# Keys and queries turned raw, with their high and low parts moved into place by DMA, twelve maxima a head instead of fifteen, and seven of nine low parts on GpSimd

### Which function is being tuned?

```python
def _attn_ref(q, k, v):                     # each (4, 8, 1152, 64), fp32
    q_pool = q.reshape(B, H, S // 2, 2, D).mean(axis=3)
    scores = scale * np.matmul(q_pool, k.transpose(0, 1, 3, 2))
    scores = scores - np.max(scores, axis=-1, keepdims=True)
    attn = np.exp(scores)
    attn = attn / (np.sum(attn, axis=-1, keepdims=True) + 1e-09)
    return np.matmul(attn, v)
...
    x = attn_out.transpose(0, 2, 1, 3).reshape(B * S, H * D)      # (2304, 512)
    h = x @ w_in                                                   # w_in (512, 1024)
    solu = h * softmax(h)
    ln = (solu - mu) / np.sqrt(var + 1e-06) * g_ln
    return ln @ w_out                                              # w_out (1024, 512)
```

### What was edited?

The keys are no longer split before they are turned, nor are the pooled queries: TensorE turns the raw fp32 tiles, two tiles of 64 columns in one 128 x 128 transpose, five transposes a head for keys and five a pair of heads for queries. ScalarE rounds the turned block into the high part; VectorE subtracts it from the same PSUM bank to make the low part (`low_k`, `low_q`). Eleven DMAs (five of keys a head, six of queries a pair) build the score operands from them. GpSimd keeps the pooling of the queries and the rounding of the values; VectorE makes the values' low part (`low_v`). The maxima come from 64-row operands in 12 blocks a head, of up to 512 columns. GpSimd makes the low parts of seven tiles and VectorE of two, with rings of four and two buffers where they were two and four. The first weights of the projections, which were issued behind the last maxima, are issued three steps before the end of the attention. The lists of a step are reordered on every engine; the bound on the values moves from the bank of the weighed values into the bank of the turns. Guards for heads outside the range are left out below.

```diff
+    BLOCK_TILES = [0, 2, 4, 6, 7]
+    NB = len(BLOCK_TILES)
+    PLACES = [0, 2, 4, 6, 1, 3, 5, 7, 8]
+    EVEN = KT // 2
+    TURNS = [(0, 3), (3, NB)]
+    NT = len(TURNS)
+    MAXIMA = 2 * QT + 2
+    POOL_LO = [1, 2, 4, 5, 6, 7, 8]
     DVE_LO = [t for t in range(KT) if t not in POOL_LO]
-    DRING, PRING = 4, 2
+    DRING, PRING = 2, 4
...
+            def move_keys(m):
+                r = m.j % 2
+                if m.within(2, HEADS):
+                    sp.wait_ge(scored, m.count(lambda h: KT * (h - 1)))
+                evens, odds = slice(0, EVEN * P), slice(EVEN * P, KT * P)
+                sp.wait_ge(k_high_done, m.count(lambda h: NT * (h + 1)))
+                sp.dma_start(kT[0:D, r, :, evens].bitcast(fp32),
+                             k_high[0:D, r, evens].bitcast(fp32).unsqueeze(1).to_broadcast([D, 2, EVEN * P])
+                             ).then_inc(k_moved[r], 16)
+                sp.dma_start(kT[D:P, r, 0, odds].bitcast(fp32), k_high[D:P, r, :].bitcast(fp32)).then_inc(k_moved[r], 16)
+                sp.dma_start(kT[0:D, r, 1, odds].bitcast(fp32), k_high[D:P, r, :].bitcast(fp32)).then_inc(k_moved[r], 16)
+                sp.wait_ge(k_low_done, m.count(lambda h: NT * (h + 1)))
+                sp.dma_start(kT[D:P, r, 0, evens].bitcast(fp32), k_low[0:D, r, evens].bitcast(fp32)).then_inc(k_moved[r], 16)
+                sp.dma_start(kT[0:D, r, 0, odds].bitcast(fp32), k_low[D:P, r, :].bitcast(fp32)).then_inc(k_moved[r], 16)
+            def move_queries(m):
+                s, half = m.j % UH, EVEN * HALF
+                if m.within(UH, HEADS):
+                    sp.wait_ge(scored, m.count(lambda h: KT * (h - 2)))
+                sp.wait_ge(q_high_done, m.count(lambda h: NT * (h // 2 + 1)))
+                for rows in (slice(0, D), slice(D, P)):
+                    sp.dma_start(qT_high[rows, s:s + 2, 0:half].bitcast(fp32),
+                                 q_high[0:D, :, 0:half].bitcast(fp32)).then_inc(q_high_moved[s // 2], 16)
+                    sp.dma_start(qT_high[rows, s:s + 2, half:SQ].bitcast(fp32),
+                                 q_high[D:P, :, :].bitcast(fp32)).then_inc(q_high_moved[s // 2], 16)
+                sp.wait_ge(q_low_done, m.count(lambda h: NT * (h // 2 + 1)))
+                sp.dma_start(qT_low[0:D, s:s + 2, 0:half].bitcast(fp32),
+                             q_low[0:D, :, 0:half].bitcast(fp32)).then_inc(q_low_moved[s // 2], 16)
+                sp.dma_start(qT_low[0:D, s:s + 2, half:SQ].bitcast(fp32),
+                             q_low[D:P, :, :].bitcast(fp32)).then_inc(q_low_moved[s // 2], 16)
...
+                if isinstance(n.i, int) and n.j == HEADS - 3:
+                    sp.dma_start(w_in_raw[:, :, :], w_in.rearrange("(t p) f -> p t f", p=P)).then_inc(w_loaded, 16)
+                    sp.dma_start(g_sb[:, :], g_ln.rearrange("(t p) -> p t", p=P),
+                                 allow_slow_non_contiguous=True).then_inc(w_loaded, 16)
+                if n.j % 2 == 0:
+                    load_queries(n + 4)
+                move_keys(n + 1)
+                if n.j % 2 == 0:
+                    move_queries(n + 2)
+                load_values(n + 2)
+                move_maxima(n + 1)
+                load_keys(n + 3)
+            steps(sp, load, -4, UH, HEADS - UH, HEADS + 1, UH)
...
+            def pool_q(m):
+                pool.wait_ge(q_loaded, m.count(lambda h: 16 * (h // 2 + 1)))
                 if m.within(2, HEADS):
+                    pool.wait_ge(q_turned, m.count(lambda h: NT * (h // 2)))
+                nc.gpsimd.tensor_tensor(q_sum[:, :].rearrange("p (t d) -> p t d", d=D), q_raw[:, :, 0, :],
+                                        q_raw[:, :, 1, :], ALU.add).then_inc(q_pooled, 1)
+            def round_v(m):
                 r, scale = m.j % 2, v_scale[:, m.j % UH:m.j % UH + 1]
                 pool.wait_ge(v_scale_ready, m.count(lambda h: h + 1))
                 if m.within(2, HEADS):
                     pool.wait_ge(pv_done, m.count(lambda h: QT * (h - 1)))
                 pool.sem_inc(pool_pass, 1)
+                nc.gpsimd.tensor_scalar(v_parts[:, r, :, D:2 * D], v_raw[:, r], scale, 1.0,
+                                        ALU.mult, ALU.mult).then_inc(v_rounded, 1)
...
             def step(n):
+                low_part(n - 1, 1)
+                low_part(n - 1, 2)
                 low_part(n - 1, 3)
+                low_part(n - 1, 4)
+                if n.j % 2 == 1:
+                    pool_q(n + 3)
+                low_part(n - 1, 5)
+                low_part(n - 1, 6)
+                round_v(n)
+                low_part(n, 0)
                 begin_projections(n, 1)
-                split_v(n)
-                split_k(n + 3)
-                low_part(n, 0)
-                low_part(n, 1)
-                if n.j % 2 == 1:
-                    split_q(n + 3)
                 begin_projections(n + 1, 0)
-                low_part(n, 2)
                 begin_projections(n, 2)
             attention(pool, step)
...
-                r, cols = m.j % 2, slice(c * CW, (c + 1) * CW)
-                act.wait_ge(k_turned, m.count(lambda h: NCH * h + c + 1))
-                if m.within(2, HEADS):
-                    act.wait_ge(scored, m.count(lambda h: KT * (h - 2) + (c + 1) * CH))
-                nc.scalar.activation(kT_both[:, r, cols], tr_ps[:, 0:CW], ACT.Copy).then_inc(k_placed, 1)
+                r, cols = m.j % 2, block_columns(c)
+                act.wait_ge(k_turned, m.count(lambda h: NT * h + c + 1))
+                if c == 0 and m.within(2, HEADS):
+                    act.wait_ge(smax_scored, m.count(lambda h: MAXIMA * (h - 1)))
+                    act.wait_ge(k_moved[r], m.count(lambda h: 80 * (h // 2)))
+                nc.scalar.activation(k_high[:, r, cols], tr_ps[:, 0:cols.stop - cols.start],
+                                     ACT.Copy).then_inc(k_high_done, 1)
...
+                turned, cols = turned_queries(c)
+                act.wait_ge(q_turned, m.count(lambda h: NT * (h // 2) + c + 1))
+                if c == 0 and m.within(2, HEADS):
+                    act.wait_ge(q_high_moved[(m.j // 2 - 1) % 2], m.count(lambda h: 64 * ((h // 2 + 1) // 2)))
+                nc.scalar.activation(by_block(q_high[:, :, cols]), turned, ACT.Copy).then_inc(q_high_done, 1)
...
+            def low_k(m, c):
+                r, cols = m.j % 2, block_columns(c)
+                dve.wait_ge(k_high_done, m.count(lambda h: NT * h + c + 1))
+                nc.vector.tensor_tensor(k_low[:, r, cols], tr_ps[:, 0:cols.stop - cols.start],
+                                        k_high[:, r, cols].bitcast(fp32), ALU.subtract).then_inc(k_low_done, 1)
+            def low_q(m, c):
+                turned, cols = turned_queries(c)
+                dve.wait_ge(q_high_done, m.count(lambda h: NT * (h // 2) + c + 1))
+                if c == 0 and m.within(2, HEADS):
+                    dve.wait_ge(q_low_moved[(m.j // 2 - 1) % 2], m.count(lambda h: 32 * ((h // 2 + 1) // 2)))
+                nc.vector.tensor_tensor(by_block(q_low[:, :, cols]), turned,
+                                        by_block(q_high[:, :, cols]).bitcast(fp32),
+                                        ALU.subtract).then_inc(q_low_done, 1)
             def reduce_scores(m, o):
-                c, j = o // QT, o % QT
-                rows = P if j < FULL else HALF
-                dve.wait_ge(smax_scored, m.count(lambda h: NCH * QT * h + o + 1))
-                nc.vector.reduce_max(chunk_max[0:rows, m.j % 2, j, c:c + 1],
-                                     smax_ps[(NCH * QT * m.j + o) % 2][0:rows, 0:CW], AX.X).then_inc(smax_reduced, 1)
+                r, bank = m.j % 2, smax_ps[o % 2]
+                dve.wait_ge(smax_scored, m.count(lambda h: MAXIMA * h + o + 1))
+                if o < 2 * FULL:
+                    found, scores = chunk_max[:, r, o // 2, o % 2:o % 2 + 1], bank[:, 0:EVEN * P]
+                elif o == 2 * FULL:
+                    found = chunk_max[:, r, 0:FULL, 2]
+                    scores = bank[:, 0:FULL * P].rearrange("p (j c) -> p j c", c=P)
+                else:
+                    c = o - 2 * FULL - 1
+                    found, scores = chunk_max[0:HALF, r, FULL, c:c + 1], bank[0:HALF, 0:EVEN * P if c < 2 else P]
+                nc.vector.reduce_max(found, scores, AX.X).then_inc(smax_reduced, 1)
...
+            def low_v(m):
+                r = m.j % 2
+                dve.wait_ge(v_rounded, m.count(lambda h: h + 1))
+                nc.vector.scalar_tensor_tensor(v_parts[:, r, :, 0:D], v_raw[:, r], v_scale[:, m.j % UH:m.j % UH + 1],
+                                               v_parts[:, r, :, D:2 * D], ALU.mult, ALU.subtract).then_inc(v_split, 1)
...
-                low_part(n - 1, 8)
+                if n.j % 2 == 0:
+                    low_q(n + 2, 1)
+                reduce_scores(n + 1, 7)
                 begin_projections(n, 5)
                 begin_projections(n, 4)
-                reduce_scores(n + 1, 7)
```

(179 more changed lines are left out.)

216 lines of the change are left out of this document (70 added, 146 removed).

### Where does the old version spend its time?

The page is one execution under the profiler, slowest core; times in us unless marked ns, Lnnn a source line. Parts: engine busy times, 40 slices in busy tenths (PEclk is TensorE's granted clock), DMA queues, the critical chain, the costliest instruction groups (busy, mean ns, idle before and its releaser), DMA issues.

```text
span 788.0 us, 21264 instructions
## 1 busy us (share of the span) xinstructions
PE 704.4 (89%) x7496; PEld 604.4 (77%) x7496; DVE 605.7 (77%) x1106; ACT 492.4 (62%) x892; POOL 433.8 (55%) x375
## 2 busy tenths in 40 slices
PE   3889898889999989999899899958899999999996
PEld 2568787877878878878788787857788888888885
DVE  5688988889889889898898998857756565655552
ACT  3388788877887888878878888754423222232321
POOL 2577978779788797797887977634010100100000
PEclk9999999999999999999999999987999999999998
DMA  4332233222432243223322322231110101001011
GB/s 150 90 106 64 77 88 108 81 60 75 113 82 75 60 105 105 60 75 92 103 75 60 101 64 47 47 108 48 62 27 15 27 13 27 21 19 27 13 27 27
DMA packets 41796, 51.68 MB, mean 66 GB/s; under 512 B 24672, under 2 KB 24672, under 8 KB 41760
## 3 DMA queue, kind: packets, MB, share of 16 engines
q1 hardware_dynamic: 41760, 51.18, 24.9%
HBM read 32.51 MB, written 4.72 MB: 47 GB/s over the span
## 4 chain that ended last, share of the span: by engine, by line
PE 58%; DVE 19%; issue 13%; DMA 4%; ACT 3%; SPq 2%; DVEq 1%; ACTq 0%; POOLq 0%; POOL 0%
PE h_ps L978 12%; PE y_ps L1099 11%; DVE chunk_max L675 9%; PE smax_ps L903 8%; PE st_ps L923 6%; PE st_ps L924 5%; DVE p_low L696 5%; PE pv_ps L946 4%; PE pv_ps L948 3%; PE pv_ps L947 3%; PE zt_ps L1079 2%; SPq L295 2%; DMA qT_low<-neg_max 1%; ACT qT_high L518 1%; PE tr_ps L883 1%
## 5 line engine op out<-in xcount | busy, mean ns | idle before, releaser
L675 DVE TENSOR_REDUCE chunk_max<-smax_ps 128x1 f32<-128x384 f32 (+1 forms) x480 | 248.1, 547 | 50.5 <-PE smax_ps L903 48.3
L531 ACT ACTIVATE p_high<-st_ps 128x576 f16<-128x576 f32 x288 | 190.8, 663 | 85.1 <-PE st_ps L924 82.0
L424 POOL TENSOR_TENSOR p_low<-p_pool,p_high 128x576 f16<-128x576 f32 x128 | 187.4, 1469 | 92.5 <-ACT p_pool L551 92.2
L903 PE MATMUL smax_ps<-kT_both,qT_high 128*128 128x384 f32 (+1 forms) x480 | 169.6, 386 | 28.6 <-DVE chunk_max L675 21.6
L923 PE MATMUL st_ps<-qT_high,kT_both 128*128 128x288 f32 x576 | 182.0, 327 | 4.9 <-DMA qT_low<-neg_max 3.6
L946 PE MATMUL pv_ps<-v_parts,p_high 128*128 128x65 f16 x1440 | 165.3, 196 | 16.5 <-DVE p_low L696 16.5
L696 DVE TENSOR_TENSOR p_low<-p_dve,p_high 128x576 f16<-128x576 f32 x160 | 173.1, 1083 | 3.6 <-ACT p_dve L551 3.6
L924 PE MATMUL st_ps<-qT_low,kT_one 128*128 128x288 f32 x576 | 164.8, 297 | 0.0
L946 PEld LDWEIGHTS pv_ps<-v_parts,p_high 128*128 128x128 f16 x1440 | 131.3, 99 | 41.8 <-DVE p_low L696 16.8
L947 PE MATMUL pv_ps<-v_parts,p_high 128*128 128x64 f16 x1440 | 162.8, 194 | 0.0
L948 PE MATMUL pv_ps<-v_parts,p_low 128*128 128x65 f16 x1440 | 161.9, 195 | 0.0
(11 more groups left out here) (84 smaller groups left out, 1153.3 us busy)
## 6 DMA issues: line engine op xcount, KB each, us to landing
k_raw<-in_k SPq DMA_DIRECT2D x32, 288.0 KB, 3.5
q_raw<-in_q SPq DMA_DIRECT2D x16, 576.0 KB, 4.0
v_raw<-in_v SPq DMA_DIRECT2D x32, 288.0 KB, 3.4
kT_one<-kT_both SPq DMA_DIRECT2D x32, 288.0 KB, 4.2
out<-y_sb SPq DMA_DIRECT2D x36, 128.0 KB, 2.3
qT_high<-qT_high SPq DMA_DIRECT2D x15, 288.0 KB, 3.1
qT_low<-neg_max SPq DMA_DIRECT2D x128, 0.5 KB, 2.0
w_in_raw<-in_w_in SPq DMA_DIRECT2D x1, 2048.0 KB, 7.8
```

Source lines behind the costliest of these rows:

```text
L424: nc.gpsimd.tensor_tensor(weights_of(p_low, r, t), p_pool[:, s, :], weights_of(p_high, r, t), ALU.subtract).then_inc(pool_low, 1)
L531: nc.scalar.activation(weights_of(p_high, r, t).rearrange("p (g c) -> p g c", g=2), scores_of(n, t), ACT.Exp, scale=SM_SCALE)
L675: nc.vector.reduce_max(chunk_max[0:rows, m.j % 2, j, c:c + 1], smax_ps[(NCH * QT * m.j + o) % 2][0:rows, 0:CW], AX.X).then_inc(smax_reduce ...
L903: nc.tensor.matmul(smax_ps[(NCH * QT * m.j + o) % 2][0:rows, 0:CW], qT_high[:, m.j % UH, j * P:j * P + rows], kT_both[:, m.j % 2, c * CW:( ...
```

### What were the times without the change?

| | before |
|---|---|
| median of the runs | 788.34 us |
| profiled execution, its own time | 789.8 us |
| its span in the profile | 788.0 us |
| TensorE busy (PE) | 704.4 us, 89% |
| weight load busy (PEld) | 604.4 us, 77% |
| VectorE busy (DVE) | 605.7 us, 77% |
| ScalarE busy (ACT) | 492.4 us, 62% |
| GpSimd busy (POOL) | 433.8 us, 55% |
| mean granted TensorE clock | 0.987 |

### What happened to the run time?

The kernel now needs 7.5% more time.

The changed kernel took 848.26 us (median of 4 runs, 841.72 to 851.64) against 788.27 us before: the ratio is 1.0754, with a 95% interval from 1.0676 to 1.0833. Its profiled execution took 851.64 us, with a span of 849.8 us and a mean granted TensorE clock of 0.95 (0.987 before).

The account below looks back on a forecast made before the run. The prediction took VectorE to bound the attention, in mutual waits with TensorE: 788 us before, less 22 for VectorE's net over 32 heads, less 8 at the attention's end, gives 758 us, 8 times in 10 between 738 and 788.

Parts of the forecast that it names:

- VectorE is the fullest engine, so what it sheds shortens the period: Attention, per head: VectorE, busy 13.9 of 15.9 us, was taken as fullest, so work it sheds should shorten the period.
- The net on VectorE is 0.7 us a head, 22 us in all: Attention, VectorE: sheds 3.3 us a head, takes on 1.1 and 1.8, saves 0.3 on maxima; 22 us over 32 heads.
- More DMA traffic should hide: Attention: the added DMA traffic starts a step ahead and should hide, so no time was counted for it.
- About 8 us at the end of the attention: End of attention: first weights loaded three steps earlier should end waits of VectorE (8.5 us) and TensorE (11.2), gaining about 8.
- The way to the other side that was named: Attention: VectorE's list waits for ScalarE and GpSimd, 1.3 us a head, giving 799 us; slower had chance 0.17.

### Why was the prediction wrong?

The forecast was 758 us, faster; measured were 848.3 us, 7.5% slower. The main cause is a price on TensorE for which the forecast had no term: the maxima now come from 64-row matmuls that stand among 128-row matmuls, and every switch costs. With this one thing undone, the changed kernel took 790.9 us instead of 848.3.

- **"VectorE is the fullest engine, so what it sheds shortens the period."** This is the step that failed. It set TensorE's own busy time aside (299.6 of 337 us before, more than VectorE's 295.2) and counted the new blocks for the maxima at VectorE alone, as fewer instructions over the same columns. In the changed kernel a 64-row score block and the 128-row score matmul behind it take 0.42 + 0.33 us; with 128 rows and the same columns they take 0.23 + 0.13. That is 0.39 us, and 0.2 us where both neighbours weigh the values. By an estimate from these two it is some 3 us for some eleven places a head, in a period of 15.9 us of which TensorE was busy 14.1. TensorE became the limit: VectorE waited 65.7 us for score blocks from 200 to 537 us, and TensorE's weight load 0.8 us for VectorE. The reverse test agrees: the kernel before with 64 rows in twelve of its fifteen blocks went from 788.6 to 855.9 us. The Trainium skill says in "TensorEngine Tiling (Array Packing)", section Key Properties, that changing the tiling mode drains TensorE; the traces fit this for the change of rows, with 0.42 - 0.23 = 0.19 us at the block and 0.33 - 0.13 = 0.20 us at the matmul behind it, though they show the time and not the drain itself.

- **No term for the place of the loop.** TensorE's loop over four heads was fetched anew on every pass: 69 instruction fetches against 24. At each jump back TensorE stood about 3 us, and then ran some us at 1.2 GHz. Moved by 108 semaphore increments added ahead of TensorE's first work, the changed kernel fetched 24 times and took 824.9 us; the same 108 increments in the kernel before raised its fetches to 70 and its time to 815.9 us. Less the later start that the added instructions cost (11.2 and 8.0 us), the stalls are worth up to 34.6 us in the changed kernel and 19.2 us in the kernel before, where TensorE had slack. So the same jump costs 6 to 7 us when TensorE is the limit and about 4 us when it isn't. The Trainium skill says in "Runtime: NRT & Kernel Launch", section Instruction fetch mechanics, that instructions are fetched in blocks of 16 KiB and that a taken branch to a block outside the current window of two blocks stalls until its block is fetched. The size agrees (1.13 MB in 69 fetches is 16.4 KB each). It also says that prefetch is purely sequential, with no instruction cache that benefits from spatial locality; but the kernel before ran its six passes and all the rest on 24 fetches, where the loop that is fetched anew adds 45, nine for each of 5 jumps. So a loop body of several blocks can stay, and the measurement decides. That the borders of the blocks decide which loop stays is inferred from the two opposite results, not seen.

- **"The net on VectorE is 0.7 us a head, 22 us in all."** VectorE shed more than that, 1.3 us a head. In the changed kernel with 128-row maxima and the loop moved (781.3 us) it was busy 244.9 of 300 us at 15.45 us a head, which is 12.6 us where it was 13.9; the low parts that it kept also got shorter (0.80 us instead of 1.09). But the period fell by only 0.4 us a head (63.5 to 61.8 us for four).

- **"More DMA traffic should hide."** In that same kernel it did not: the transfers that build the query operand hold 16.2% of the chain from 200 to 500 us, more than any other line. This is the likeliest reason why the period fell less than VectorE's work; it was read from the chain and not isolated.

- **"About 8 us at the end of the attention."** The waits for the weights are gone, but only some 3 us came: the last four heads took 68.6 us before and 64.0 us in the kernel of 781.3 us, which is 5.1 and 2.2 us more than four heads in mid-course. On VectorE the same preparation got slower. The groups that make the weights' two parts, duration min, median, max in ns, in the kernel before:

```profile
L780 DVE CAST wi_high<-w_in_raw x4: 683/690/1776, 529.6 to 541.4; 128x1024 fp32r<-128x1024 f32 x4
L782 DVE TENSOR_TENSOR wi_low<-w_in_raw,wi_high x4: 1225/1226/2218, 530.3 to 543.2; 128x1024 fp32r<-128x1024 f32 x4
```

  and in the changed kernel:

```profile
L826 DVE CAST wi_high<-w_in_raw x4: 681/1360/1773, 583.6 to 601.2; 128x1024 fp32r<-128x1024 f32 x4
L828 DVE TENSOR_TENSOR wi_low<-w_in_raw,wi_high x4: 2181/2189/2191, 584.5 to 603.0; 128x1024 fp32r<-128x1024 f32 x4
```

  By the medians that is 4 x (0.67 + 0.96) = 6.5 us, which can account for the 5 us that are missing; no run isolated it.

- **The way to the other side that was named** (VectorE's list waiting for ScalarE and GpSimd, 799 us) was not the cause. With those lists untouched and only the rows of the maxima's matmuls put back to 128, the time was 790.9 us. Of this the stalls at the jumps are some 20 us: with the loop moved as well it was 781.3 us, in which 11.2 us are the later start.

The sum that the runs give, where the late start is taken as 11.2 us: from 788.3 us before, the rest of the change brings about -18 us (781.3 less 11.2 is 770.1), the switches +43.6 us (824.9 - 781.3), the jumps +34.6 us; together 848.3 us. The last two lean on each other: with the jumps left in, the switches are worth 57.3 us, and with the switches gone, the jumps some 20 us.

### What carries over to other kernels?

Price every engine that an edit touches, also the one that only gets "the same columns in fewer instructions": a matmul of 64 rows among matmuls of 128 rows cost 0.2 to 0.4 us at each place here, so keep the row count or put such matmuls side by side (two in a row took 0.54 to 0.57 us, one alone 0.36). When a long loop on TensorE changes, compare the count of instruction fetches on the two pages first: it showed here, in one line, a loss of 31 to 35 us that has nothing to do with the work in the loop, and moving the loop took it away or brought it about.

### What did the runs show of the hardware that was not expected?

- 108 semaphore increments ahead of TensorE's first work were not hidden in its idle time: its first turn came 11.2 us later in the changed kernel (17.43 instead of 6.20 us) and 8.0 us later in the kernel before, at 17.4 us in both.
- VectorE's subtraction of two SBUF operands (128x1024, fp32) took 1.23 us while GpSimd stood still and 2.19 us in the changed kernel, where GpSimd makes low parts meanwhile. Where the two overlapped at the end of the attention of the kernel before, the one that started second was the slow one: VectorE's subtraction from 540.26 us took 1.23 us and GpSimd's low part from 540.51 us 2.12; GpSimd's from 543.07 us took 1.28 us and VectorE's from 543.21 us 2.22. These are two overlaps; no run isolated it.
- The stall at a jump costs twice: 3.19 us standing, and then the granted clock was 0.56 in the 7 us from 321 to 328 us, where score matmuls took 0.24 instead of 0.13 us.
